# The inner layer of the last chunk as seven pairs of blocks with seven block products each, and the orders of VectorE, ScalarE and GpSimd arranged around them

## What was changed

The last chunk's hidden blocks are taken in eight pairs. The first pair is computed as before (`first_pair`, 48 products). For each of the seven others the inner layer is a 2x2 matrix of blocks (two hidden blocks by two halves of the 512 inputs) times a 2x2 one (two halves of the inputs by two halves of 384 tokens), and is computed by seven block products of six products each (`last_product`). This needs four sums of blocks of x (VectorE) and, for each pair, four sums of blocks of the weights (GpSimd), and high and low parts of all of them (ScalarE, VectorE). Three products of each pair are copied out of their banks by ScalarE, and VectorE adds them up. The inner weights of these pairs are loaded as given and not in their split form. The outer layer is taken group by group between the pairs in the order `LAST`; the last group is opened for five units with the blocks of pair 6 and closed with those of pair 7, then come the second layer's first seven block products, then the last three units. The second layer's weights are placed, loaded and split later than before; `w2_out` is multiplied by `g_ln` on ScalarE, and three of its eight low parts are made by GpSimd. VectorE's splits of weights stand between adds that free banks.

```diff
+NPAIR3 = NF1 // 2
+LAST = [("P", 0), ("P", 1), ("P", 2), ("B", 0), ("P", 3), ("P", 4), ("B", 1), ("P", 5), ("P", 6), ("B", 2), ("P", 7), ("B", 3)]
+PRODUCTS3 = [(S2, T2, 2), (A11, B11, 0), (S1, T1, 1), (S3, T3, 2), (A12, B21, 0), (S4, B22, 1), (A22, T4, 2)]
+L6, L1, L5, L7, L2, L3, L4 = range(7)
+SETS3 = ((0, 1, 2), (3, 4, 5))
...
+Y3_BANKS = (6, 7, 3, 4) * 6 + (6, 7, 0, 1, 2, 4, 6, 7)
+OPEN3 = 5
+BEFORE_PAIR0 = 5
...
+W2_ORDER = [T2, B11, T1, T3, B21, B22, T4]
+W2_FIRST = 4
+W2O_DVE = 5
...
+        def h3_source(p, q):
+            a, b, c = SETS3[p % 2]
+            if p == 0:
+                return bank[FIRST3[q]][:, 0:CHL]
+            return (bank[a][:, 0:CHL], kept3[:, 4], bank[b][:, 0:CHL], bank[c][:, 0:CHL])[q]
...
+            def load_set(p, after):
+                if after is not None:
+                    sp.wait_ge(l_done, l_at(after, L4))
+                s = WSET[p]
+                raw = w3_raw[s][:, 0:4].rearrange("p a k n -> p (a k n)")
+                sp.dma_start(raw, w1_in[:, 2 * p:2 * p + 2].rearrange("p j k n -> p (j k n)")).then_inc(w3_in[s], 16)
...
+            sp.wait_ge(yb_done, B3)
+            load_set(3, None)
+            load_last(4)
+            load_last(5)
+            load_set(4, 1)
+            load_set(5, 2)
+            for n in range(6, 10):
+                load_last(n)
+            sp.wait_ge(l_done, l_at(3, L4))
...
+            load_set(6, 4)
+            for n in range(10, 14):
+                load_last(n)
+            load_set(7, 5)
+            for n in range(14, 18):
+                load_last(n)
+            sp.wait_ge(l_done, l_at(NPAIR3 - 1, L4))
+            for j in range(0, NF2, 2):
+                sp.dma_start(xs_raw[:, W2_OUT_SLOTS[j // 2], 0:2 * DM], w2_out[:, j:j + 2].rearrange("p j n -> p (j n)"))\
+                    .then_inc(w2o_in, 16)
...
+            def sum_w3(p):
+                s = WSET[p]
+                a11, a12, a21, a22, s1, s2, s3, s4 = [w3_raw[s][:, n] for n in range(8)]
+                pool.wait_ge(w3_in[s], set_loads(p))
+                pool.tensor_tensor(s1, a21, a22, ALU.add).then_inc(w3_sum, 1)
+                pool.tensor_tensor(s3, a11, a21, ALU.subtract).then_inc(w3_sum, 1)
+                pool.wait_ge(w3_sum, 4 * p - 3)
+                pool.tensor_tensor(s2, s1, a11, ALU.subtract).then_inc(w3_sum, 1)
+                pool.wait_ge(w3_sum, 4 * p - 1)
+                pool.tensor_tensor(s4, a12, s2, ALU.subtract).then_inc(w3_sum, 1)
...
+            sum_w3(1)
+            pool.wait_ge(xs_sum_done, 4)
+            sum_w3(2)
+            late = None
+            for kind, n in LAST:
+                if late is not None:
+                    g_low(h3_index(late, 2))
+                    if n == 3 and kind == "B":
+                        sum_y(0)
+                    g_low(h3_index(late, 3))
+                    late = None
+                if kind == "P":
+                    if n == 5:
+                        sum_w2i()
+                    elif n == 6:
+                        sum_w2i_last()
+                        pool.memset(st[:], -0.5).then_inc(powc_done, 1)
+                    g_low(h3_index(n, 0))
+                    g_low(h3_index(n, 1))
+                    late = n
+                elif n == 0:
+                    sum_w3(3)
+                    sum_w3(4)
+                elif n == 1:
+                    sum_w3(5)
+                    sum_w3(6)
+                elif n == 2:
+                    sum_w3(7)
+                else:
+                    y_low(0, 0)
+                    y_low(0, 1)
...
+            def w3_high(p):
+                s = WSET[p]
+                act.wait_ge(w3_in[s], set_loads(p))
+                act.activation(w3_hi[s][:, A11:A12 + 1], w3_raw[s][:, 0:2], ACT.Copy).then_inc(w3_hi_done, 1)
+                act.wait_ge(w3_sum, 4 * p)
+                act.activation(w3_hi[s][:, A22:S4 + 1], w3_raw[s][:, 3:8], ACT.Copy).then_inc(w3_hi_done, 1)
+            def keep3(p, product):
+                act.wait_ge(l_done, l_at(p, product))
+                if p > 1:
+                    act.wait_ge(l_added, 3 * (p - 1) - (product == L6))
+                act.activation(kept3[:, product], bank[SETS3[p % 2][PRODUCTS3[product][2]]][:, 0:CHL], ACT.Copy).then_inc(l_kept, 1)
...
+            for b in XS_ORDER[:4]:
+                xs_high(b)
+            w3_high(1)
+            for b in XS_ORDER[4:]:
+                xs_high(b)
...
+            late = None
+            for kind, n in LAST:
+                if late is not None:
+                    g_high(h3_index(late, 2))
+                if kind == "P" and n:
+                    keep3(n, L6)
+                    keep3(n, L1)
+                if late is not None:
+                    g_high(h3_index(late, 3))
+                    late = None
+                if kind == "P":
+                    if n:
+                        keep3(n, L5)
+                    if n == NPAIR3 - 1:
+                        w2i_high(W2_ORDER[W2_FIRST])
+                    tanh(h3_index(n, 0))
+                    tanh(h3_index(n, 1))
+                    g_high(h3_index(n, 0))
+                    tanh(h3_index(n, 2))
+                    g_high(h3_index(n, 1))
+                    if n == 0:
+                        w3_high(2)
+                    tanh(h3_index(n, 3))
+                    late = n
+                elif n == 0:
+                    for i in range(2 * KC):
+                        first_y3(i)
+                        if i == 1:
+                            w3_high(3)
+                        if i == 4:
+                            w3_high(4)
+                elif n == 1:
+                    w3_high(5)
+                    w3_high(6)
+                elif n == 2:
+                    for b in W2_ORDER[:2]:
+                        w2i_high(b)
+                    w3_high(7)
+                    for b in W2_ORDER[2:W2_FIRST]:
+                        w2i_high(b)
+                else:
+                    y_high(0, 0)
+                    y_high(0, 1)
+                    for b in W2_ORDER[W2_FIRST + 1:]:
+                        w2i_high(b)
+                    y_high(0, 2)
+                    for j in range(W2O_DVE):
+                        w2o_high(j)
...
+            def w3_low(p):
+                s = WSET[p]
+                dve.wait_ge(w3_sum, 4 * p)
+                dve.wait_ge(w3_hi_done, 2 * p - 1)
+                dve.tensor_tensor(w3_lo[s][:, 0:2], w3_raw[s][:, 0:2], w3_hi[s][:, A11:A12 + 1].bitcast(F32), ALU.subtract)\
+                    .then_inc(w3_split, 1)
+                dve.wait_ge(w3_hi_done, 2 * p)
+                dve.tensor_tensor(w3_lo[s][:, 3:8], w3_raw[s][:, 3:8], w3_hi[s][:, A22:S4 + 1].bitcast(F32), ALU.subtract)\
+                    .then_inc(w3_split, 1)
+            def sum3(p, other):
+                dve.wait_ge(l_kept, 3 * (p - 1) + (3 if other == L5 else 2))
+                dve.tensor_tensor(kept3[:, other], kept3[:, other], kept3[:, L1], ALU.add).then_inc(l_sum, 1)
+            def add3(p, q):
+                a, b, c = [bank[x][:, 0:CHL] for x in SETS3[p % 2]]
+                if q == 1:
+                    dve.wait_ge(l_done, l_at(p, L7))
+                    dve.wait_ge(l_sum, 2 * p - 1)
+                    dve.tensor_tensor(kept3[:, 4], c, kept3[:, L5], ALU.add).then_inc(l_added, 1)
+                elif q == 2:
+                    dve.wait_ge(l_done, l_at(p, L3))
+                    dve.wait_ge(l_sum, 2 * p)
+                    dve.tensor_tensor(b, b, kept3[:, L6], ALU.add).then_inc(l_added, 1)
+                else:
+                    dve.wait_ge(l_done, l_at(p, L4))
+                    dve.tensor_tensor(c, c, kept3[:, L1], ALU.add).then_inc(l_added, 1)
...
+                if s == CHUNK_STARTS[NC] - 4:
+                    for b in XS_ORDER[:2]:
+                        xs_low(b)
+                if s == CHUNK_STARTS[NC] - 3:
+                    for b in XS_ORDER[2:4]:
+                        xs_low(b)
+                if s == CHUNK_STARTS[NC] - 2:
+                    xs_add()
+                if s == CHUNK_STARTS[NC] - 1:
+                    xs_add_last()
+                    xs_low(T2)
...
+            def y0_low():
+                dve.wait_ge(y_hi_done, 3)
+                dve.wait_ge(y_sum, 4)
+                dve.tensor_tensor(y_lo[:, S1:S4 + 1], y_raw[:, S1:S4 + 1], y_hi[:, S1:S4 + 1].bitcast(F32), ALU.subtract)\
+                    .then_inc(y0_split, 1)
...
+            late = None
+            for kind, n in LAST:
+                if late is not None:
+                    silu(h3_index(late, 3))
+                    late = None
+                if kind == "P":
+                    if n:
+                        sum3(n, L5)
+                        add3(n, 1)
+                        sum3(n, L6)
+                        silu(h3_index(n, 0))
+                        add3(n, 2)
+                        silu(h3_index(n, 1))
+                        add3(n, 3)
+                    else:
```

(186 more changed lines are left out.)

346 lines of the change are left out of this document (177 added, 169 removed).

## The program it belongs to

```python
def _moe_ref(x, w_in, w_out):          # x 2304x512, w_in 512x2048, w_out 2048x512
    h = x @ w_in
    g = h * (1.0 / (1.0 + np.exp(-h)))
    return (g @ w_out).astype(np.float32)

def _moe2_ref(x, w_in, w_out, g_ln):   # w_in 512x1024, w_out 1024x512
    h = x @ w_in
    e = np.exp(h - np.max(h, axis=-1, keepdims=True))
    solu = h * (e / (np.sum(e, axis=-1, keepdims=True) + 1e-09))
    mu, var = ...                      # mean and variance of solu over the last axis
    ln = (solu - mu) / np.sqrt(var + 1e-06) * g_ln
    return (ln @ w_out).astype(np.float32)
```

## Baseline

| what | value |
|---|---|
| median of 3 runs (lowest, highest) | 828.37 us (827.13, 829.22) |
| profiled execution, its own time / its span | 829.01 us / 827.2 us |
| TensorE matmul busy over the span | 799.7 us (97%) |
| VectorE, ScalarE, GpSimd busy over the span | 536.9, 436.6, 439.8 us |
| 500 to 550 us: TensorE, VectorE, ScalarE, GpSimd busy | 50.00, 11.26, 20.09, 18.35 us |
| 550 to 600 us: the same | 50.00, 24.74, 15.40, 26.21 us |
| TensorE's granted clock, 500 to 600 us | 1.00 |

### Its profile

How to read it: one execution, slowest core, us unless ns; L and a number is a source line. 1 busy time by engine, 2 the same in 40 slices (tenths; PEclk the granted TensorE clock), 3 DMA queues, 4 the chain that set the end, 5 groups by cost and what they waited for, 6 DMA issues and landing times.

```text
span 827.2 us, 12894 instructions
## 1 busy us (share of the span) xinstructions
PE 799.7 (97%) x4466; PEld 682.2 (82%) x4466; DVE 536.9 (65%) x1016; ACT 436.6 (53%) x953; POOL 439.8 (53%) x455
## 2 busy tenths in 40 slices
PE   5888899999999999999999999999999999999998
PEld 3666788888888888878888889999999888888886
DVE  6889685786965857777675342144439677766673
ACT  5889676665655646656555234325135444444431
POOL 6898477767754546456454314173535545545510
PEclk8889999999999999999999999999999999999999
DMA  6622348668575455364543458333300000000001
GB/s 162 176 80 63 107 163 284 201 213 270 174 255 186 136 186 171 108 205 146 170 144 128 153 156 314 130 123 132 119 22 0 26 26 27 22 17 26 26 13 51
DMA packets 68431, 105.71 MB, mean 128 GB/s; under 512 B 29072, under 2 KB 40336, under 8 KB 68240
## 3 DMA queue, kind: packets, MB, share of 16 engines
q1 hardware_dynamic: 68064, 104.85, 38.7%
q10 hardware_dynamic: 304, 0.05, 0.0%
HBM read 83.38 MB, written 21.50 MB: 127 GB/s over the span
## 4 chain that ended last, share of the span: by engine, by line
PE 87%; DVE 7%; POOL 2%; ACT 1%; issue 1%; SPq 1%; DMA 1%; POOLq 0%; DVEq 0%; ACTq 0%
PE banks L1577 23%; PE banks L1589 22%; PE banks L1732 11%; PE banks L1659 10%; PE banks L1553 6%; PE banks L1526 5%; PE banks L1477 4%; PE banks L1719 2%; DVE pt_lo L1212 2%; PE banks L1483 1%; PE banks L1543 1%; DVE neg_max L1194 1%; POOL prob L740 1%; DMA q_raw<-in_q_t 1%; DVE phi L1161 1%
## 5 line engine op out<-in xcount | busy, mean ns | idle before, releaser
L1589 PE MATMUL banks<-g_hi,wr 128*128 128x512 f32 (+1 forms) x640 | 196.0, 375 | 0.4 <-POOL g_lo L758 0.4
L1589 PEld LDWEIGHTS banks<-g_hi,wr 128*128 128x128 f32 x640 | 118.5, 188 | 15.2 <-POOL g_lo L758 0.8
L1577 PE MATMUL banks<-xc_hi,wr 128*128 128x512 f32 x384 | 130.6, 401 | 0.0
L740 POOL TENSOR_SCALAR prob<-prob,inv_sum,gate_all 128x576 f32<-128x576 f32 (+2 forms) x144 | 106.4, 749 | 40.5 <-DVE inv_sum L1205 40.4
L758 POOL TENSOR_TENSOR g_lo<-gu,g_hi 128x512 fp32r<-128x512 f32 x48 | 63.6, 1326 | 117.5 <-ACT g_hi L936 117.4
L1589 PE MATMUL banks<-g_lo,wr 128*128 128x512 f32 (+1 forms) x320 | 117.6, 367 | 0.0
L894 ACT ACTIVATE pt_hi<-banks 128x512 fp32r<-128x512 f32 x144 | 71.6, 519 | 50.5 <-PE banks L1526 49.0
L1212 DVE TENSOR_TENSOR pt_lo<-banks,pt_hi 128x512 fp32r<-128x512 f32 x144 | 81.7, 585 | 8.0 <-ACT pt_hi L894 7.0
L887 ACT ACTIVATE prob<-banks,neg_max 128x576 f32<-128x576 f32 (+2 forms) x144 | 78.1, 549 | 14.0 <-DVE neg_max L1194 10.3
L1577 PEld LDWEIGHTS banks<-xc_hi,wr 128*128 128x128 f32 x384 | 72.2, 188 | 14.2
L1526 PE MATMUL banks<-ident,prob 128*128 128x128 f32 x400 | 65.4, 287 | 10.7 <-DVE pt_lo L1212 7.2
(11 more groups left out here) (146 smaller groups left out, 1878.5 us busy)
## 6 DMA issues: line engine op xcount, KB each, us to landing
wr<-split_w SPq DMA_DIRECT2D x96, 512.0 KB, 3.5
split_w<-wr SPq DMA_DIRECT2D x32, 512.0 KB, 4.6
k_raw<-in_k_t SPq DMA_DIRECT2D x16, 288.0 KB, 3.1
out<-o SPq DMA_DIRECT2D x18, 256.0 KB, 2.0
q_raw<-in_q_t SPq DMA_DIRECT2D x16, 256.0 KB, 2.8
vm_raw<-in_v_main SPq DMA_DIRECT2D x16, 256.0 KB, 3.4
wr_raw<-in_w_in SPq DMA_DIRECT2D x16, 256.0 KB, 4.0
wr_raw<-in_w_out SPq DMA_DIRECT2D x16, 256.0 KB, 4.0
```

The costliest lines, as they stand in the source:

```text
L740: pool.tensor_scalar(pr, pr, inv_sum[i % 2][:, columns(t, h)], gate, ALU.mult, ALU.mult).then_inc(prob_done, 1)
L1577: mm = pe.matmul(out_bank, w[:, a, k], x[:, k], start=(i == 0), stop=(i == 3 * KC - 1))
L1589: mm = pe.matmul(out_bank, w[:, a, k], g, start=(i == 0), stop=(i == 11))
```

## Forecast, written ahead of the run

The prediction took TensorE to bound the last chunk: 828.4 us, less 7.3 us for 42 fewer products, plus 0.9 us for gaps at seams, gives 822.0 us, range 820.3 to 825.0.

## On the chip

New time over old: 0.995, so faster.

| | before | after |
|---|---|---|
| median (lowest, highest), six runs each | 827.80 us (826.67, 829.72) | 823.86 us (822.83, 825.16) |
| ratio after / before, 95% interval | | 0.995 (0.9933 to 0.9966) |
| profiled execution: its own time / its span | 829.01 / 827.2 us | 822.83 / 821.0 us |
| from the first product of the last chunk to the last product of all | 489.76 to 823.57: 333.8 us | 487.20 to 817.38: 330.2 us |
| TensorE products (x of the page) | 4466 | 4424 |

The change made the kernel faster by 3.9 us, or 0.5%. The two profiled executions lie further apart than the medians: the one after is the lowest of its six, and in it the last chunk begins 2.6 us earlier. That lead is there long ahead of the changed code: TensorE's 601st product started at 110.45 us after and at 113.16 us before.

A forecast was written before the change was run, and what follows sets the result against it.

The forecast's parts named there:

- The count and the price of the products: Last chunk's inner layer: 384 products become 342, 42 fewer at 173 ns each on TensorE, 7.3 us less.
- No gaps within the pairs in steady state: Seven pairs of the last chunk: added work fits on other engines beside TensorE's 7.3 us; gaps expected only at seams.
- its own strongest case against it: Each of seven pairs: a later product waits for copy, sum and add, about 2 us exposed; 835 us; slower given 0.04.
- The forecast's list for ScalarE: Per pair on ScalarE: 7 operations near 524 ns, 3.7 us, and four tanhs, 2.0 us; said to fit.
- The gaps at the seams: TensorE gaps at the last chunk's first pair and the start of the last layer, 0.9 us together.
- GpSimd's sums of 256 columns: Four per pair on GpSimd, each taken as shorter than 1,053 ns; said to fit.
- the weights' splits: VectorE, per pair: 1,792 columns by the 1,412 ns of 1,024, 2.5 us, mostly in the outer layer's 16.6 us.

## Review

### Why the prediction was right, and why it gave too much

**The outcome and its main cause.** The kernel went from 827.80 to 823.86 us because TensorE, which bounds the last chunk, has 42 products of 384 columns less there at 173 ns each: 7.3 us. Putting 42 such products back, into the same order of work, gave 830.93 us. That is 7.1 us more than the changed kernel, in the trace 5.7 us from the chunk's first product to the last of all, where 1.3 us of idle time were filled. Of the 7.3 us, 3.2 came back as three gaps on TensorE at two seams of the new order, and 0.4 more in longer steps right behind the first of them. The forecast was a gain of 6.4 us, from 828.4 to 822.0; 3.9 us came.

**The count and the price of the products: right.** The prediction said 384 products become 342, each worth the 173 ns that ScalarE's cadence of 2.08 us per twelve shows, and the page counts 4466 and 4424 products.

**No gaps within the pairs in steady state: right.** The prediction held that the copy, the sum and the add of each pair hide behind other products; its own strongest case against it was about 2 us exposed in each of seven pairs. In pairs 2 to 7 TensorE had no step over 0.3 us; only pair 1 had gaps. One pair took VectorE near 5.0 us by its median durations, as forecast (four silus, three bank adds and two sums, all near 0.56 us), and 5.6 us with the mean of the sums, 0.82, against 7.3 us of products. That slack absorbed even a sum of 2.10 us and a silu of 1.82 us in pair 6. The forecast's list for ScalarE left out the high parts of the weights, 0.6 and 1.3 us a pair; for pairs 2 to 7 this cost TensorE nothing.

**The gaps at the seams: the places right, the size wrong.** The prediction named the first pair and the start of the second layer and gave them 0.9 us together. They took 1.63 + 0.29 us in pair 1 and 1.28 us before the last block product of the second layer's first pair, 3.2 us. This term makes most of the difference between the predicted 822.0 and the measured 823.9: 2.3 us too little here, against 0.6 us the other way because the sum started from 828.4 and the median of six before is 827.8. With both set right, 827.8 - 7.3 + 3.2 is 823.7. The 0.9 us had no sum behind it, and all durations were taken as if each engine ran by itself. What this left out is that VectorE's operations with two inputs from SBUF are not 0.74 or 0.95 us long while GpSimd adds or subtracts in SBUF: in the changed kernel a low part of 512 columns took 0.74 us alone and 1.78 us beside GpSimd's sums, a split of 768 columns 0.95 us alone and up to 1.77 us. GpSimd's sums of 256 columns, which the prediction took for shorter than 1.05 us each, took 0.73 us alone and up to 1.99 us beside VectorE. The change put more of both kinds at the same time into both seams.

**Shown for the second layer's gap.** With GpSimd's two sums moved to VectorE, which then had two more operations, the five low parts took 0.74 us each, the gap of 1.28 us was gone and the stretch from the chunk's first product to the last of all fell from 330.2 to 329.1 us. Moving the two long ones of the low parts behind the first tile's scaling, where they took 0.74 us each, closed it as well, but 0.6 us came back as idle time before the last block product of the next pair.

**Shown for pair 1's gaps.** The trace names ScalarE's copy as what TensorE waited for. It was not the cause: with ScalarE's high parts of pair 2's weights moved away from ahead of it, the wait went over to the sixth and seventh products (1.3 and 0.5 us) and the stretch did not fall (330.6 us). With VectorE's low parts of the same weights put later too, it was 329.9 us, 0.3 less than in the changed kernel. With GpSimd's sums of weights for pairs 1 and 2 replaced by fills, which read nothing, it fell by 2.3 us to 327.8, and both gaps were gone. VectorE did not have less to wait for in it: from its first split of x to the last silu of pair 0 it went through the same 24 operations without a pause of over 0.11 us in both kernels, in 23.8 us with the sums and in 20.7 us with the fills. The sum closes: 333.8 us before, less 7.3 us of products, plus the 1.3 us of the gap that this run still had, is 327.8.

**What the profile before had already shown.** In it the mean of the second layer's low parts of 1,024 columns was 1,412 ns, and the prediction used this mean for the weights' splits. The shortest of them was 1,215 and the longest 2,327 ns: the view of this one line of the kernel before has

```profile
L1352 DVE TENSOR_TENSOR w_in_lo<-w_in_raw,w_in_hi x7: 1215/1220/2327, 567.9 to 611.1; 128x1024 fp32r<-128x1024 f32 x7
```

The long one, from 588.22 us, began while a GpSimd subtraction of 1,024 columns ran (587.07 to 589.46), as the timelines of the two engines show:

```profile
588.22 2.33 DVE L1352 TENSOR_TENSOR w_in_lo<-w_in_raw,w_in_hi 128x1024 fp32r<-128x1024 f32 x1
...
587.07 2.39 POOL L840 TENSOR_TENSOR y_lo<-y_raw,y_hi 128x1024 fp32r<-128x1024 f32 x1
```

VectorE was busy for only 24.74 of the 50 us from 550 to 600 us, and TensorE did not wait, so it cost nothing there.

**The rule behind it.** In the traces VectorE's operations with two SBUF inputs and GpSimd's that read SBUF lengthen each other, by the numbers above. The Trainium skill, "SBUF — State Buffer", section "SBUF: two separate sides", says that VectorE and GpSimd share one pair of SBUF ports as an exclusive lock: a VectorE operation with two SBUF inputs and a GpSimd operation that reads SBUF do not run together, and the later one is blocked until the other ends. The traces agree: the low part that began at 614.46 us, beside a GpSimd sum from 614.24 to 615.69, ended at 616.24 us, about 0.55 us after the sum; GpSimd's second sum, begun at 615.65, ended at 617.39, 1.15 us after that low part; and the next low part ended at 617.94, again 0.55 us after the sum, so the two engines took turns; silus that read a bank kept their 0.54 to 0.56 us throughout; fills, which read nothing, left the split beside them at 0.96 us.

### What to carry to other kernels

When work moves off TensorE onto VectorE and GpSimd together, add up the two engines' operations at each seam as if they shared one queue, as far as both read SBUF, before calling either of them half idle. Look at the shortest and the longest of a group and not only at its mean: where a factor of two lies between them for one shape, see what the other engine did at the long ones. And where a copy or an add that is named as the releaser stands in a long queue, look for what made the queue late before moving the releaser.

### What the hardware showed beyond expectation

- VectorE, 512 columns, two SBUF inputs: 0.74 us alone, 1.78 us with a GpSimd sum at its side. The blocking goes both ways: GpSimd's two sums took 1.45 and 1.74 us there, against 1.28 and 1.29 us in the kernel before, where VectorE did no more than one add that reads a bank.
- Moving two operations from GpSimd to VectorE brought VectorE's next add forward: from the start of the five low parts it came 5.4 us later in the changed kernel and 4.1 us later with the two sums on VectorE.
- The last chunk began between 487.2 and 489.8 us in the eight traces. Nearly all of that arose early: TensorE's 601st product started between 110.45 and 113.16 us, and from there to the chunk it was 376.5 to 376.8 us in each. So differences of 1 us and less were read from the stretch behind it, where kernels that are alike agree well: TensorE's last 900 products, from start to start, took 188.15 to 188.18 us in six of the seven traces with the new order, and 188.94 in the one that has a new gap there.
